# Routing stage: tau moved into the embeddings, the last copy moved to VectorE, a split moved behind the first rows, wide idle products

**Trace summary.** How to read it: one execution, slowest core, us unless ns; L and a number is a source line. 1 busy time by engine, 2 the same in 40 slices (tenths; PEclk the granted TensorE clock), 3 DMA queues, 4 the chain that set the end, 5 groups by cost and what they waited for, 6 DMA issues and landing times.

```text
span 874.1 us, 13235 instructions
## 1 busy us (share of the span) xinstructions
PE 843.5 (96%) x4756; PEld 721.6 (83%) x4757; DVE 398.0 (46%) x626; ACT 311.3 (36%) x509; POOL 244.9 (28%) x229
## 2 busy tenths in 40 slices
PE   6799999999999999999999999999999699999996
PEld 6687887878778998898989988899988678878885
DVE  3567686867683513231324214141231522796225
ACT  2455565656552412120203202031141312775233
POOL 5769777977943000000000000000000311233112
PEclk9899999999999999999999999999999889999998
DMA  7752444425002202020022002020001051696310
GB/s 189 232 152 69 102 102 103 103 69 136 15 14 98 97 1 97 6 92 0 1 97 96 0 0 96 0 97 13 25 25 37 25 197 67 219 337 218 136 36 26
DMA packets 27944, 74.79 MB, mean 86 GB/s; under 512 B 3703, under 2 KB 3703, under 8 KB 27904
## 3 DMA queue, kind: packets, MB, share of 16 engines
q1 hardware_dynamic: 25504, 67.35, 24.9%
q0 software_dynamic: 2240, 6.30, 2.2%
q10 hardware_dynamic: 160, 0.59, 0.3%
HBM read 69.50 MB, written 5.77 MB: 86 GB/s over the span
## 4 chain that ended last, share of the span: by engine, by line
PE 88%; DVE 3%; DMA 2%; issue 1%; ACT 1%; POOL 0%; POOLq 0%; DVEq 0%; ACTq 0%
PE L L502 23%; PE L L440 23%; PE ring L413 8%; PE scores L379 8%; PE L L604 7%; PE L L630 7%; PE ring L392 6%; PE scores L401 1%; DVE negmax L828 1%; PE L L612 1%; ACT a L661 1%; DMA out<-o,destc 1%; DMA xr<-token_rows,sourcec 1%; PE L L587 1%; PE PM L522 1%
## 5 line engine op out<-in xcount | busy, mean ns | idle before, releaser
L440 PE MATMUL L<-xTh,w1h 128*128 128x384 f32 x384 | 128.5, 335 | 0.0
L440 PE MATMUL L<-xTh,w1l 128*128 128x384 f32 x384 | 128.4, 334 | 0.0
L440 PE MATMUL L<-xTl,w1h 128*128 128x384 f32 x384 | 128.3, 334 | 0.0
L699 ACT ACTIVATE hh<-L 128x384 fp32r<-128x384 f32 x96 | 46.7, 492 | 201.0 <-PE L L440 200.9
L502 PE MATMUL L<-w2h,hh 128*128 128x512 f32 x288 | 114.4, 397 | 0.0
L502 PE MATMUL L<-w2h,hl 128*128 128x512 f32 x288 | 113.7, 395 | 0.0
L502 PE MATMUL L<-w2l,hh 128*128 128x512 f32 x288 | 113.6, 394 | 0.0
L1088 POOL IOTA counts<- 128x128 f32 x1 | 0.2, 243 | 404.2 <-PE L L571 404.2
L927 DVE SCALAR_TENSOR_TENSOR hl<-L,hh 128x384 fp32r<-128x384 f32 x96 | 52.9, 558 | 123.7 <-ACT hh L699 123.3
L661 ACT ACTIVATE a<-scores,negmax 128x1152 f32<-128x1152 f32 x72 | 88.0, 1223 | 40.6 <-DVE negmax L828 40.5
L934 DVE SCALAR_TENSOR_TENSOR acc<-L,pw,acc 128x512 f32<-128x512 f32 x36 | 27.0, 750 | 160.1 <-PE L L502 160.1
(11 more groups left out here) (187 smaller groups left out, 1419.0 us busy)
## 6 DMA issues: line engine op xcount, KB each, us to landing
raw<-in_v SPq DMA_DIRECT2D x48, 512.0 KB, 5.6
raw<-in_w SPq DMA_DIRECT2D x32, 512.0 KB, 5.6
rawK<-in_kT SPq DMA_DIRECT2D x32, 288.0 KB, 4.6
rawQ<-in_qT SPq DMA_DIRECT2D x30, 288.0 KB, 5.9
V<-in_vr SPq DMA_DIRECT2D x16, 288.0 KB, 2.9
token_rows<-acc SPq DMA_DIRECT2D x9, 256.0 KB, 2.0
rawQ<-in_qT ACTq DMA_DIRECT2D x2, 288.0 KB, 6.3
xr<-token_rows,sourcec POOLq DMA_INDIRECT x14, 3.8
```

Of the source, the lines that this page charges most:

```text
L440: last = pe.matmul(L1[i % L1_BANKS][:, 0:CW], w[:, d, wf], x[:, cols], start=(n == 0), stop=(n == 3 * DT - 1))
L699: act.activation(hh[c % 2][:, f, :], L1[i % L1_BANKS][:, 0:CW], ACT.Relu) \
```

**Timings so far.**

| | us |
|---|---|
| median of 3 runs | 874.89 |
| lowest, highest | 872.31, 875.51 |
| profiled execution, its own time | 875.87 |
| its span | 874.1 |
| PE busy | 843.5 (96%) |
| DVE busy | 398.0 (46%) |
| ACT busy | 311.3 (36%) |
| POOL busy | 244.9 (28%) |

**Task.**

```python
xn = x / (np.linalg.norm(x, axis=-1, keepdims=True) + 1e-06)
en = expert_emb / (np.linalg.norm(expert_emb, axis=-1, keepdims=True) + 1e-06)
logits = xn @ en.T / tau
expert_idx = np.argmax(logits, axis=1)
logits_shift = logits - logits.max(-1, keepdims=True)
probs = np.exp(logits_shift)
probs /= probs.sum(-1, keepdims=True) + 1e-09
gate_w = probs[np.arange(N), expert_idx]
for e in range(E):
    mask = expert_idx == e
    h = np.maximum(x[mask] @ w1[e], 0.0)
    out[mask] = gate_w[mask, None] * (h @ w2[e])
```

**Change tried.** The division by tau moves from the token norms to the embeddings' norms (once, early). The raw logits are then compared directly, and the factor of the token's norm is applied only to the shifted logits that go into the exponential. The last turned tile is copied by VectorE instead of ScalarE. The first two parts of the low second weights of the first sorted expert no longer stand ahead of the first gathered rows on VectorE; all four stand behind them. The idle products change from float32 128x128 to 512 columns of float32r, with 12 as before in the first place and 18 instead of 14 in the second.

```diff
--- before.py
+++ after.py
@@ -45,10 +45,9 @@
 EARLY_SPLIT = 2
 
 W2_FIRST = 3
-EARLY_W2 = 2
 TURN_AT = {3: ((4, 0, None),), 4: ((2, 1, 0), (5, 2, 1)), 5: ((2, 3, 2), (5, 4, 3)), 6: ((4, 5, 4),),
            7: ((4, 6, 5),), 8: ((4, 7, 6),)}
-WARM_RANKED, WARM_GATHERED = 12, 14
+WARM_RANKED, WARM_GATHERED = 12, 18
 CH = 3
 CW = N // CH
 TPC = CW // P
@@ -273,7 +272,7 @@
             x_hi x_lo w1_hi w1_lo w2_hi w2_lo l1_ready h_hi l1_free l2_ready l2_free
             pool_step ident_ready emb_sq emb_sqrt emb_step en_t en_ready x1t_ready x1t_copied
             sq_done lg_ready nx_ready route_step shift_ready ex_ready oh_ready counts_ready counts_copied
-            rank_ready spot_ready spots_ready vals_ready inverse_ready source_ready source_set gather_begun table_ready
+            rank_ready spot_ready spots_ready vals_ready inverse_ready source_ready source_set gather_begun x1t_last table_ready
             x_stored xr_in xt_ready xs_hi xs_lo m1_ready relu_done ht_ready h2_hi
             h2_lo m2_ready o2_ready out_done acc_zero consts_ready
             dest_set o2_free""".split()
@@ -517,7 +516,10 @@
             def logits(tt):
                 if tt == 0:
                     pe.wait_ge(S["en_ready"], 1)
-                pe.wait_ge(S["x1t_copied"], tt + 1)
+                if tt == NT - 1:
+                    pe.wait_ge(S["x1t_last"], 1)
+                else:
+                    pe.wait_ge(S["x1t_copied"], tt + 1)
                 for d in range(DT):
                     last = pe.matmul(PM[:, tt * E2:(tt + 1) * E2], x1T[tt % 2][:, d, :], enT[:, d, :],
                                      start=(d == 0), stop=(d == DT - 1))
@@ -558,7 +560,7 @@
 
             def keep_warm(n):
                 for i in range(n):
-                    pe.matmul(L2[2][:, 0:P], ident[:], ident[:], start=True, stop=True)
+                    pe.matmul(L2[2][:], w1h[:, 0, 0:P], w1h[:, 0, 0:512], start=True, stop=True)
 
             pe.wait_ge(S["consts_ready"], 1)
             pe.wait_ge(S["oh_ready"], 1)
@@ -733,10 +735,13 @@
                 act.activation(xnorm[:, tiles], sqsum[:, tiles], ACT.Sqrt).then_inc(S["nx_ready"], 1)
 
             for tt in range(NT):
-                act.wait_ge(S["x1t_ready"], tt + 1)
-                if tt >= 2:
-                    act.wait_ge(S["lg_ready"], tt - 1)
-                copy(x1T[tt % 2][:].rearrange("p d q -> p (d q)"), L1[tt % 2][:]).then_inc(S["x1t_copied"], 1)
+                if tt == NT - 1:
+                    act.wait_ge(S["l2_free"], L2_BANKS + NT * E1)
+                else:
+                    act.wait_ge(S["x1t_ready"], tt + 1)
+                    if tt >= 2:
+                        act.wait_ge(S["lg_ready"], tt - 1)
+                    copy(x1T[tt % 2][:].rearrange("p d q -> p (d q)"), L1[tt % 2][:]).then_inc(S["x1t_copied"], 1)
                 if tt:
                     act.wait_ge(S["sq_done"], tt)
                 act.activation(L1[2][:], acc[:, tt, 0:D], ACT.Square, accum_out=sqsum[:, tt:tt + 1]) \
@@ -808,7 +813,7 @@
 
             def embeddings():
                 dve.wait_ge(S["emb_sqrt"], 1)
-                dve.tensor_scalar(embnorm[:, 2:3], embnorm[:, 1:2], NEPS, None, ALU.add).then_inc(S["emb_step"], 1)
+                dve.tensor_scalar(embnorm[:, 2:3], embnorm[:, 1:2], NEPS, taub[0:E2, 0:1], ALU.add, ALU.mult).then_inc(S["emb_step"], 1)
                 dve.wait_ge(S["emb_step"], 1)
                 dve.reciprocal(embnorm[:, 3:4], embnorm[:, 2:3]).then_inc(S["emb_step"], 1)
                 dve.wait_ge(S["emb_step"], 2)
@@ -967,17 +972,22 @@
             def over_e(v):
                 return v.unsqueeze(2).to_broadcast([P, NT, E2])
 
+            dve.wait_ge(S["x1t_ready"], NT)
+            dve.wait_ge(S["lg_ready"], NT - 2)
+            dve.tensor_copy(x1T[(NT - 1) % 2][:].rearrange("p d q -> p (d q)"), L1[(NT - 1) % 2][:]) \
+                .then_inc(S["x1t_last"], 1)
             dve.wait_ge(S["nx_ready"], 2)
-            chain(dve.tensor_scalar(xnorm[:], xnorm[:], NEPS, taub[:, 0:1], ALU.add, ALU.mult))
+            chain(dve.tensor_scalar(xnorm[:], xnorm[:], NEPS, None, ALU.add))
             chain(dve.reciprocal(rnorm[:], xnorm[:]))
             dve.wait_ge(S["lg_ready"], NT)
-            chain(tt_(scaled[:], PM[:, 0:NT * E2].rearrange("p (t e) -> p t e", e=E2), over_e(rnorm[:]), ALU.mult))
-            chain(dve.tensor_reduce(top[:], scaled[:], AX.X, ALU.max))
-            chain(tt_(onehot[:], scaled[:], over_e(top[:]), ALU.is_equal))
+            logit = PM[:, 0:NT * E2].rearrange("p (t e) -> p t e", e=E2)
+            chain(dve.tensor_reduce(top[:], logit, AX.X, ALU.max))
+            chain(tt_(onehot[:], logit, over_e(top[:]), ALU.is_equal))
             chain(tt_(preferences[:], onehot[:], prefer[:].unsqueeze(1).to_broadcast([P, NT, E2]), ALU.mult))
             chain(dve.tensor_reduce(pick[:], preferences[:], AX.X, ALU.max))
             tt_(onehot[:], preferences[:], over_e(pick[:]), ALU.is_equal).then_inc(S["oh_ready"], 1)
-            tt_(shifted[:], scaled[:], over_e(top[:]), ALU.subtract).then_inc(S["shift_ready"], 1)
+            chain(tt_(scaled[:], logit, over_e(top[:]), ALU.subtract))
+            tt_(shifted[:], scaled[:], over_e(rnorm[:]), ALU.mult).then_inc(S["shift_ready"], 1)
 
             te = NT * E2
             dve.wait_ge(S["counts_ready"], 1)
@@ -1033,7 +1043,6 @@
             chain(dve.scalar_tensor_tensor(out=dest[:], in0=L1[0][:, 0:NS], scalar=-1.0, in1=nobody[:],
                                            op0=ALU.add, op1=ALU.add))
             chain(dve.tensor_copy(gate[:], L1[0][:, NS:2 * NS]))
-            weights_lo(1, E1 + 1, range(EARLY_W2))
 
 
             def rows_lo(t):
@@ -1045,7 +1054,7 @@
             dve.wait_ge(S["table_ready"], 4)
             slots = dve.value_load(tab[0:1, 2, 0:1], min_val=1, max_val=SLOTS)
             rows_lo(0)
-            weights_lo(1, E1 + 1, range(EARLY_W2, DT))
+            weights_lo(1, E1 + 1)
             with dve.Fori(0, slots) as t:
                 begun = dve.value_load(tab[0:1, 1, ds(t, 1)], min_val=1, max_val=E2)
                 begun1 = dve.value_load(tab[0:1, 1, ds(t + 1, 1)], min_val=1, max_val=E2)
```

**Effect.** The kernel needs nearly the same time, 0.22% less.

| | before | after |
|---|---|---|
| median of 20 runs (us) | 874.78 | 872.34 |
| lowest, highest | 872.31, 879.25 | 870.75, 875.65 |
| ratio (95% interval) | | 0.9978 (0.9968 to 0.9988) |
| profiled execution: its own time, span | 875.87, 874.1 | 874.57, 872.8 |
| mean granted clock of the span | 0.983 | 0.986 |

The medians differ by 2.4 us; the ratio in the table says 0.22% (0.12 to 0.32), which is 1.9 us (1.0 to 2.8). The profiled execution of the changed kernel is one of its slower ones, so its parts are set beside the whole with care.

What follows compares the result with a forecast made beforehand. From the first mixture's last expert to the first sorted tile, one serial chain of small steps, not TensorE, was taken as the bound; 0.45 + 0.9 + 1.0 = 2.4 us off 874.9 gave 872.5 us, range 870.6 to 874.9.

Steps and rivals of the forecast that it cites:

- the norms: Routing stage: the reciprocal ends under the logits, so the first maximum starts near 680.9 instead of 681.34; about 0.45 us saved.
- the gather: First gather on GpSimd, 1.94 us, ends with two early w2l parts; moving these behind the first rows saves 0.9 us.
- the clock: Round the first gather: the clock's fall slowed some eleven products, 2.1 us; even chance of holding now, 1.0 us counted.
- a clock at half when the 18 products begin: Before the rows' turn: the products take 7.7 us, ending about 2.7 us after the rows land; about 876.3 us, called unlikely.
- The multiplication that moved behind the one-hot: Routing stage: multiplying by the reciprocal moves to where VectorE waits for the counts anyway; no size of its own given.
- almost without waits behind this stage: After the routing stage: TensorE was said to work almost without waits to the end; no time counted for later waits.

**Why the prediction was right in its sum and wrong in some steps.**

The forecast was 872.5 us, from 0.45 us for the norms, 0.9 for the gather and 1.0 for the clock; the median of 20 runs was 872.34 us, against 874.78 before. The sum fits, but the terms do not stand as they were put: one came out more than twice as large, one at nothing in the profiled execution, and a later wait that was left out took some of the lead back. That the sum still fits is in part luck.

The stage meant below runs from VectorE's last addition of the dense mixture to the first turned hidden part of the routed one. The sorted products are those of the gathered rows, which TensorE begins with 18 after it has turned the rows; the inverse is the group of 18 small products that makes the sorted list.

**The main cause of the shorter stage is TensorE's clock at the start of the sorted products.** Before, the granted clock fell to 0.50 (1.2 of the 2.4 GHz) while TensorE stood almost idle round the first gather, and the first 18 sorted products took 6.71 us. With the change it stays at 1.00 there, and they take 4.47 us: 2.2 of the 2.9 us by which this stage became shorter (29.41 to 26.56 us). Of the rest, 0.34 us are the earlier maximum, and 0.28 us a shorter way from the start of the rows' turn to the first product. With the wide idle products put alone into the old kernel they take 4.47 us too; with the narrow ones put back into the changed kernel they take 6.89. Over all executions the time at half clock, worked out from each one's mean granted clock, sank from a mean of 27.6 to 22.2 us; with the narrow products put back it stayed at 27.0, and only in kernels with 18 wide products did it come to less than 25. Width alone does not do it: with 14 wide products, which end 1.9 us before the turn, the clock fell and the first 18 took 6.63 us; with 18 TensorE was idle for 0 to 1.1 us there. The Trainium skill, page "TensorE: Matmul & The Clock Gate", section "What's actually happening", says that the look at TensorE's activity runs freely beside the kernel, so that the same kernel meets it at another phase each time. The runs agree in so far as the 20 executions of the changed kernel spent between 13.9 and 31.4 us at half clock; at which phase each met it no run here shows.

**The clock was mis-sized.** I gave it an even chance of holding through the gather and counted 1.0 us. It held at the sorted start in all five traces with 18 wide products, and gave 2.2 us there. What I called unlikely, a clock at half when the 18 products begin, happened in three of those five, where it fell as they began; but it came back after about 3.4 us, so the products took nearly 6 us and not the 7.7 that I gave, and the time did not come out above that of before. The twelve products ahead of the inverse do bring the clock up (0.93 in 688 to 692 in the changed kernel), yet it does not always last through the inverse's 18 small products of 38 columns (0.88 in 691 to 692, then 0.50). Why it fell there is open: the same inverse kept the full clock in the five other traces, the kernel before among them.

**The gather's mechanism was right, its size and its place on the chain were not.** I took 0.9 us off because the first gather on GpSimd, 1.94 us, ended together with VectorE's two weight subtractions. Without them it takes 1.17 to 1.26 us in every trace, with them 1.94: the gain is 0.67 us or a little more, since the first gather without them is still slower than the 1.0 us of most later ones. It counts only where the idle products are over before the rows land. In the profiled changed kernel they ended 0.9 us behind the landing (697.70 against 693.37 + 3.5 = 696.8), and the gather gave nothing: with the two subtractions put back ahead of the rows, the rows were turned only 0.05 us later in the stage. Where the clock had not fallen, as with the old norms put back, the rows were turned 0.8 us earlier in the stage than with wide products alone. The Trainium skill, page "GPSIMD Engine Reference", section "8. Key points", says that GpSimd shares its SBUF interfaces with VectorE and contends with instructions of two SBUF inputs; the first gather agrees with that (1.94 against 1.26 us), but the second took 1.20 us while VectorE was within such subtractions (699.47 to 704.09), so it is not every overlap that costs.

**The norms were nearly right.** 0.45 us were forecast, and the maximum starts 0.34 us earlier (3.42 against 3.76 us into the stage), in each kernel with the new chain but one (3.62, where the logits themselves took 0.2 us longer). The missing 0.1 us is that the logits end 0.1 us later in the stage than before, as VectorE's copy does (679.85 against 679.68 us, with the stage itself 0.08 us later). The multiplication that moved behind the one-hot costs nothing, as forecast: VectorE still waits 0.45 us for the counts.

**A term was left out.** The text said that TensorE works almost without waits behind this stage. Some 70 us later it waits for gathered rows, because GpSimd starts each gather only when the scatter before it has landed, and both are slow there (8.6 and 7.7 us from issue to landing) while weights are loaded. Before it waited 0.6 us, in the changed kernel's trace 1.9, so that a lead of 2.8 us became 1.5. With the gather issued ahead of the scatter's landing the wait is gone, the same gather lands in 3.8 us though the transfer engines are as full, and the time is 869.94 us beside 875.13 for the kernel before in the same rounds (about 1.6 us of that gain is a wait at the end that was dropped as well). Whether the change itself makes this wait longer is not shown: with nearly the same lead it was 0.7, 1.1 and 1.9 us in the traces.

What stays open is how the gain (2.4 us by the medians, 1.9 by the ratio) divides over many executions. The medians alone can't say: the wide products alone gave a ratio of 0.9986 (0.9972 to 1.0), the change without them 0.9981 (0.9967 to 0.9995), the whole 0.9978 (0.9968 to 0.9988). They allow an even division as well as that of the traces, 2.2 us of 2.9 for the clock; that the wide products take the half clock away from the sorted start is shown, that they are worth 2.2 us in the average execution is not.

**What to carry to other kernels.**

Idle products must last almost until the awaited data is there: 18 wide ones left TensorE idle for 0 to 1.1 us, and the real ones started at full clock (4.47 us for the first 18); 14 left 1.9 us idle, and they did not in the trace (6.63). They can also last too long: where the clock was at half, the 18 took nearly 6 us and ended up to 0.9 us behind the data. A wait that is cut shows in the time only where nothing else ends at the same place, so look at what ends second: here the idle products hid 0.67 us of a shorter gather. And a wait in a far later stage can take part of a lead back, so follow the lead through the trace to the end before counting it.

**What the runs showed of the hardware.**

- The first gather took 1,937 to 1,939 ns on GpSimd whenever VectorE subtracted weights beside it, and 1,172 to 1,265 ns whenever it did not; yet a second gather under the same kind of subtraction took 1.20 us.
- In three of the eight traces the clock fell from 1.00 to 0.50 in the last part of or just behind the inverse's eighteen products of 38 columns, although TensorE counts as busy through their 2.2 us; in the other five it did not fall there.
- A gather of 128 rows took 3.5 us from issue to landing beside idle transfer engines and 7.7 us at one later place, where weight loads kept them 0.87 to 1.05 busy. Full engines alone do not make it slow: issued earlier, before the preceding scatter had landed, the gather of the same place took 3.8 us with the engines at 1.00.
- A kernel that did not wait for its last scatter ended 3.7 us behind that scatter's start, instead of 5.3.
